# Attention stage of a three-stage kernel rebuilt: scores by row groups, output scaling on GpSimd, squares summed in PSUM, norms of two batches in later steps

## The diff under test

The scores of a pair are no longer 6 matmuls against queries padded with zeros (128 rows, 192 columns) but 12 matmuls of 64 rows and 96 columns, one head each, on the head's rows; the padding and its memsets are gone. ScalarE copies the outputs out of PSUM, and GpSimd multiplies them by the decay in place. Squares are summed over pairs in PSUM by matmuls with 32 columns of ones, a quarter of the positions to each group of 32 partitions, so that root and reciprocal take 144 elements per partition instead of 576; matmuls with `pick` spread the result to all partitions, and the norm reads it from PSUM. The preparation of tile 0 and unit 0 is spread over more pairs, tile 1 is prepared at the end and in step 0, unit 1 is prepared in step 1, and the norms of batches 2 and 3 move to steps 3 and 5. `xr` has four buffers instead of two, key buffers are three instead of two.

In the diff, `NK` is 3, `Q4` is 144, and `N_INIT` is 8 instead of 11. Not shown are the memory map, the split of VectorE's helpers into single operations, and the spread of its tile and unit sums over the pairs 9 to 15.

```diff
-        b_sc, b_kv, b_ob, b_ss = bank[0:3], bank[3], bank[4:6], pair[R]
+
+        b_sc, b_ob, b_kv, b_ss = pair[0:2], pair[2], bank[6], bank[7]
...
-                b, p, i = u // NP, u % NP, u % 2
-                if u > 1:
-                    sp.wait_ge(s_sc, NG * (u - 1))
+                b, p, i = u // NP, u % NP, u % NK
+                if u >= NK:
+                    sp.wait_ge(s_sc, 2 * (u - NK + 1))
                 sp.dma_start(a_k[:, i, :], kT[b, p]).then_inc(d_k[i], 16)
                 if u > 3:
-                    sp.wait_ge(s_ob, 2 * (u - 3))
-                for h in range(2):
-                    rows = slice(HD * h, HD * h + HD)
-                    sp.dma_start(a_q[rows, p, h, :, :].rearrange("p c t -> p (c t)"),
-                                 qT[b, p, rows, :]).then_inc(d_q[p], 16)
+                    sp.wait_ge(s_ob, u - 3)
+                sp.dma_start(a_q[:, p, :, :].rearrange("p c t -> p (c t)"), qT[b, p]).then_inc(d_q[p], 16)
...
-                if u == 6:
+                if u == 11:
                     load_unit(0)
...
+                pe.wait_ge(d_k[i], 16 * (u // NK + 1))
+                for hf in range(2):
+                    if u:
+                        pe.wait_ge(s_mask, 2 * (u - 1) + hf + 1)
+                    for c in range(3 * hf, 3 * hf + 3):
+                        for h in range(2):
+                            rows = slice(HD * h, HD * h + HD)
+                            mm = pe.matmul(b_sc[hf][0:C, h, (c % 3) * C:(c % 3 + 1) * C],
+                                           a_k[rows, i, c * C:(c + 1) * C], a_q[rows, p, c, :],
+                                           start=True, stop=True)
+                    mm.then_inc(s_sc, 1)
+
...
+            def outputs(u):
+
                 p, i = u % NP, u % 2
-                pe.wait_ge(s_mask, NG * (u + 1))
+                pe.wait_ge(s_mask, 2 * (u + 1))
                 pe.wait_ge(s_st, (NC - 2) * (u + 1))
...
+                    pe.wait_ge(s_ev, u)
+                for c in range(NC):
+                    for h in range(2):
+                        rows = slice(HD * h, HD * h + HD)
+                        pe.matmul(b_ob[rows, c // 3, (c % 3) * C:(c % 3 + 1) * C],
+                                  a_v[0:C, p, c, rows], a_r[0:C, i, c, h, :],
+                                  start=c % 3 == 0, stop=c == 0, skip_group_check=True)
+                for c in range(1, NC):
+                    for h in range(2):
+                        rows = slice(HD * h, HD * h + HD)
+                        mm = pe.matmul(b_ob[rows, c // 3, (c % 3) * C:(c % 3 + 1) * C],
+                                       a_S[rows, i, c - 1, :], a_q[rows, p, c, :],
+                                       start=False, stop=True, skip_group_check=True)
+                mm.then_inc(s_ob, 1)
+
+            def squares(b):
+
                 if b == 0:
                     pe.wait_ge(s_init, N_INIT)
-                pe.wait_ge(s_add, 2 * (b + 1))
-                if b:
-                    pe.wait_ge(s_rms, b)
-                for th in range(2):
-                    mm = pe.matmul(b_ss[:, th, 0:HALF], ones[:, :], sq[:, 0, th * HALF:(th + 1) * HALF],
+                elif b < 3:
+                    pe.wait_ge(s_xn, 2 * KB * b)
+                for p in range(NP):
+                    pe.wait_ge(s_sq, NP * b + p + 1)
+                    for j in range(4):
+                        mm = pe.matmul(b_ss[32 * j:32 * j + 32, 0:Q4], ones[:, :], sq[:, p, j * Q4:(j + 1) * Q4],
+                                       start=p == 0, stop=p == NP - 1, skip_group_check=True)
+                mm.then_inc(s_ss, 1)
...
+            def spread(b, o, quarters):
+
+                pe.wait_ge(s_ri, b + 1)
+                for n, j in enumerate(quarters):
+                    mm = pe.matmul(o[:, n * Q4:(n + 1) * Q4], pick[:, j, :], rinv[b][:, :],
                                    start=True, stop=True)
-                mm.then_inc(s_ss, 1)
-
-            front(0)
-            for u in range(1, NA):
-                front(u)
-                back(u - 1)
-                if u > NP and u % NP == 1:
-                    sum_squares(u // NP - 1)
-            back(NA - 1)
+                mm.then_inc(s_bc, 1)
...
+            for u in range(NA):
+                scores(u)
+                if u in (6, 10, 14):
+                    squares(u // NP - 1)
+                if u in (7, 8, 11, 12):
+                    spread_half(u // 4 - 1 - (u % 4 == 0), int(u % 4 == 0))
+                states(u)
+                if u:
+                    outputs(u - 1)
+            outputs(NA - 1)
 
...
                 product(g, 0)
+                if g in NORM_AT:
+
+                    pe.wait_ge(s_d, 4 * g)
+                    for th in range(2):
...
@@ -577,7 +603,10 @@
...
                 elif g != GB:
                     pe.wait_ge(s_d, 4 * g)
                 product(g, 6)
...
+            def attended(u):
+                b, p = u // NP, u % NP
+                act.wait_ge(s_ob, u + 1)
+                act.activation(xr[b][:, p, :].rearrange("p (h t) -> p h t", h=2), b_ob[:, :, 0:HALF],
+                               ACT.Copy).then_inc(s_ev, 1)
...
             def square(u):
                 b, p = u // NP, u % NP
-                act.wait_ge(s_ev, 2 * (u + 1))
+                act.wait_ge(s_x, u + 1)
                 if b and p == 0:
                     act.wait_ge(s_ss, b)
-                act.activation(sq[:, p, :], xr[b % 2][:, p, :], ACT.Square).then_inc(s_sq, 1)
+                act.activation(sq[:, p, :], xr[b][:, p, :], ACT.Square).then_inc(s_sq, 1)
...
-                act.activation(rinv[b % 2][:, :, :], b_ss[:, :, 0:HALF], ACT.Sqrt, bias=eps_s[:, 0:1],
+                act.activation(rinv[b][:, :], b_ss[:, 0:Q4], ACT.Sqrt, bias=eps_s[:, 0:1],
                                scale=1.0 / DM).then_inc(s_rms, 1)
...
+            decayed(0)
             for u in range(NA):
-                front(u)
+                first_state(u)
+                if u + 1 < NA:
+                    decayed(u + 1)
+                if u:
+                    attended(u - 1)
                 if u > 1:
                     square(u - 2)
-                if u > NP and u % NP == 2:
+                if u >= NP + 2 and u % NP == 2:
                     root(u // NP - 1)
...
+                if g:
+                    silu(g - 1)
+                else:
+                    for i in range(4):
+                        tile_hi(1, i)
+                    root(NB - 1)
+                copy(g, 2)
...
-            def front(u):
+            def masked(u):
                 p, i = u % NP, u % 2
-                for g in range(NG):
-                    dve.wait_ge(s_sc, NG * u + g + 1)
-                    if g == 0 and u > 1:
-                        dve.wait_ge(s_ob, 2 * (u - 1))
-                    m = mask_s[0:C, 2 * p:2 * p + 2, :].rearrange("s h t -> s (h t)")
-                    m = m.unsqueeze(1).to_broadcast([C, 2, 2 * C])
+                for hf in range(2):
+                    dve.wait_ge(s_sc, 2 * u + hf + 1)
...
                     dve.tensor_tensor(
-                        a_r[0:C, i, 2 * g:2 * g + 2, :, :].rearrange("s c h t -> s c (h t)"),
-                        b_sc[g][0:C, 0:4 * C].rearrange("s (c x) -> s c x", c=2), m,
+                        a_r[0:C, i, 3 * hf:3 * hf + 3, :, :],
+                        b_sc[hf][0:C, :, 0:HALF].rearrange("s h (c t) -> s c h t", c=3), m,
                         ALU.mult).then_inc(s_mask, 1)
...
-            def back(u):
...
-                for hf in range(2):
-                    dve.wait_ge(s_ob, 2 * u + hf + 1)
-                    dve.tensor_tensor(
-                        xr[b % 2][:, p, hf * HALF:(hf + 1) * HALF].rearrange("p (c t) -> p c t", c=NC // 2),
-                        b_ob[hf][:, 0:HALF].rearrange("p (c t) -> p c t", c=NC // 2),
-                        qdec_s[:, p, :].unsqueeze(1).to_broadcast([P, NC // 2, C]),
-                        ALU.mult).then_inc(s_ev, 1)
-
-            def add_squares(b):
-                dve.wait_ge(s_sq, NP * (b + 1))
-                dve.tensor_tensor(sq[:, 0:2, :], sq[:, 0:2, :], sq[:, 2:4, :], ALU.add).then_inc(s_add, 1)
-                dve.wait_ge(s_add, 2 * b + 1)
-                dve.tensor_tensor(sq[:, 0, :], sq[:, 0, :], sq[:, 1, :], ALU.add).then_inc(s_add, 1)
+            def inverse(b):
+                dve.wait_ge(s_rms, b + 1)
+                dve.reciprocal(rinv[b][:, :], rinv[b][:, :]).then_inc(s_ri, 1)
+
+            def norm_half(b, th):
+                dve.wait_ge(s_bc, 2 * b + th + 1)
+                for k in range(KB):
+                    x = xr[b][:, k, th * HALF:(th + 1) * HALF]
...
             def norm(b):
-                dve.wait_ge(s_rms, b + 1)
...
+                dve.wait_ge(s_bc, 2 * b + 2)
                 for k in range(KB):
-                    dve.scalar_tensor_tensor(out=xr[b % 2][:, k, :], in0=xr[b % 2][:, k, :],
```

(175 more changed lines are left out.)

160 lines of the change are left out of this document (69 added, 91 removed).

## The program it belongs to

```python
scores = scale * np.matmul(q, k.transpose(0, 1, 3, 2))
Dmat = np.where(rel >= 0, gamma[:, None, None] ** rel[None, :, :], 0.0)
attn = np.matmul(scores * Dmat[None, :, :, :], v)
x = attn.transpose(0, 2, 1, 3).reshape(B * S, H * D)
xn = x / np.sqrt(np.mean(x * x, axis=-1, keepdims=True) + 1e-06) * rms_g
g = xn @ w_gate
y = (g * (1.0 / (1.0 + np.exp(-g))) * (xn @ w_val)) @ w_out
h = y @ w_in
out = np.where(h >= 1.0, h, np.where(h <= -1.0, 0.0, (h + 1.0) ** 2 / 4.0)) @ moe2_w_out
```

## Where the time went without the edit

| what | us |
|---|---|
| time, median of 3 runs | 1008.75 |
| the profiled execution's own time | 1007.9 |
| its span | 1006.1 |
| busy TensorE matmul / VectorE / ScalarE / GpSimd | 920.4 / 548.5 / 397.7 / 309.3 |
| chain of waits: first key-value products | at 10.27 |
| first product of the next stage (step 0) starts | at 124.9 |
| TensorE busy in 125 to 150, 150 to 175, 175 to 200 | 21.38, 23.16, 21.00 of 25 each |
| TensorE busy in 200 to 225 | 24.89 of 25 |
| matmul records in these four stretches | 135, 172, 135, 187 |

### One profiled run, no edit

How to read it: one execution, slowest core, us unless ns; L and a number is a source line. 1 busy time by engine, 2 the same in 40 slices (tenths; PEclk the granted TensorE clock), 3 DMA queues, 4 the chain that set the end, 5 groups by cost and what they waited for, 6 DMA issues and landing times.

```text
span 1006.1 us, 15838 instructions
## 1 busy us (share of the span) xinstructions
PE 920.4 (91%) x6608; PEld 866.5 (86%) x6608; DVE 548.5 (55%) x652; ACT 397.7 (40%) x604; POOL 309.3 (31%) x196
## 2 busy tenths in 40 slices
PE   7866788899989999999999998897898899999998
PEld 6755688899979999999999998896898878888887
DVE  6789639555596464442212468789987842222220
ACT  2434343454456455522202345554556621221220
POOL 0014033155436546300000527455586800000000
PEclk9978889899989999999999999997899999999999
DMA  8944212222322632544216244343264754434430
GB/s 244 251 111 115 68 42 89 90 90 90 103 77 90 215 113 91 189 127 156 95 45 230 98 160 136 122 136 105 100 238 136 230 152 141 121 105 132 129 105 32
DMA packets 129878, 128.14 MB, mean 127 GB/s; under 512 B 5936, under 2 KB 100272, under 8 KB 129808
## 3 DMA queue, kind: packets, MB, share of 16 engines
q1 hardware_dynamic: 129808, 127.14, 40.7%
HBM read 84.65 MB, written 42.47 MB: 126 GB/s over the span
## 4 chain that ended last, share of the span: by engine, by line
PE 65%; DVE 15%; SPq 7%; DMA 4%; issue 4%; ACT 4%; POOL 1%; ACTq 0%; DVEq 0%
PE pair L518 9%; PE pair L520 8%; PE pair L519 8%; PE pair L642 7%; PE pair L644 7%; PE pair L643 7%; SPq L287 6%; PE pair L611 5%; PE pair L613 5%; PE pair L612 5%; PE pair L452 3%; DMA wt<-wC 2%; DMA wt<-wB 2%; DVE cb L1109 2%; DVE xr L949 2%
## 5 line engine op out<-in xcount | busy, mean ns | idle before, releaser
L518 PE MATMUL pair<-xc,wc 128*128 128x288 f32 x1120 | 343.3, 306 | 41.3 <-ACT cp L736 26.7
L519 PE MATMUL pair<-xc,wc 128*128 128x288 f32 x1120 | 338.4, 302 | 0.0
L520 PE MATMUL pair<-xc,wc 128*128 128x288 f32 x1120 | 337.4, 301 | 0.0
L1168 POOL TENSOR_TENSOR wc<-wt,wc 128x512 fp32r<-128x512 f32 x140 | 223.2, 1629 | 344.1 <-DVE wt L966 330.3
L518 PEld LDWEIGHTS pair<-xc,wc 128*128 128x128 f32 x1120 | 218.0, 195 | 48.9 <-ACT cp L736 23.7
L520 PEld LDWEIGHTS pair<-xc,wc 128*128 128x128 f32 x1120 | 218.5, 195 | 0.0
L519 PEld LDWEIGHTS pair<-xc,wc 128*128 128x128 f32 x1120 | 218.4, 195 | 0.1
L736 ACT ACTIVATE cp<-pair 128x576 f32<-128x576 f32 x160 | 103.5, 647 | 196.5 <-PE pair L520 178.0
L642 PE MATMUL pair<-wq,bv 128*128 128x512 f32 x288 | 113.4, 394 | 4.7 <-DVE bv L1116 4.6
L611 PE MATMUL pair<-av,wo 128*128 128x288 f32 x384 | 114.5, 298 | 1.9 <-DVE av L1046 1.9
L612 PE MATMUL pair<-av,wo 128*128 128x288 f32 x384 | 113.9, 297 | 0.0
(11 more groups left out here) (71 smaller groups left out, 1099.8 us busy)
## 6 DMA issues: line engine op xcount, KB each, us to landing
b_scratch<-cb SPq DMA_DIRECT2D x16, 1152.0 KB, 5.1
bv_r<-b_scratch SPq DMA_DIRECT2D x18, 1024.0 KB, 5.8
a_scratch<-cb SPq DMA_DIRECT2D x24, 576.0 KB, 2.9
av_r<-a_scratch SPq DMA_DIRECT2D x8, 1728.0 KB, 8.2
wt<-wB SPq DMA_DIRECT2D x72, 128.0 KB, 2.8
wt<-wC SPq DMA_DIRECT2D x48, 128.0 KB, 3.3
a_k<-kT SPq DMA_DIRECT2D x16, 288.0 KB, 3.8
a_q<-qT SPq DMA_DIRECT2D x32, 144.0 KB, 3.9
```

The source lines that it names most:

```text
L518: pe.matmul(o, wh, xh, start=FIRST[i] and j == 0, stop=False, skip_group_check=True)
L519: pe.matmul(o, wh, xl, start=False, stop=False, skip_group_check=True)
L520: mm = pe.matmul(o, wl, xh, start=False, stop=j == 1, skip_group_check=True)
L1168: pool.tensor_tensor(wc[un % 2][:, i, 1, :, :, :], wt[un % 2][:, i, 1, :, :, :], wc[un % 2][:, i, 0, :, :, :].bitcast(F32), ALU.subtract). ...
```

## Measured

The edit saved 3.0% of the run time.

The kernel takes 978.7 us (median of 4 runs, 973.25 to 982.22), against 1008.17 us before in the same comparison: ratio 0.970, 95% interval 0.965 to 0.976. The profiled execution took 981.37 us, its span is 979.6 us.

The account below looks back on a forecast made before the run. The prediction took TensorE, then VectorE, to bound the attention stage, with loads as floor: 16 pairs at 5.4 us put step 0 near 98, 27 us earlier; plus 5 us in later steps gives 977 us, range 964 to 993.

Parts of the forecast that it names:

- VectorE was the limit, and its relief is the main cause: Later attention stage: VectorE busy 23.17 of 25 us; the change takes some 25 us off it until step 0.
- The sum: Whole kernel: 27 us from the attention stage plus 5 us from the steps after it, 32 us, so 977 us.
- TensorE as the limit of the first pairs: Start of the attention stage: TensorE limits, pairs 4.69 us apart, 2.12 of them scores, DMA engines already 94% busy.
- The breaking up of clumps and moved work: Attention stage: TensorE waited 18.4 us for masks behind clumps of norm and sum work; the change breaks the clumps up.
- The shorter scores: Attention stage: if two row groups overlap, scores fall from 2.1 to 1.1 us a pair.
- The floor of the loads: Attention stage: 1.13 MB a pair at 250 GB/s is 4.5 us, the least per pair; 5.4 expected on average.
- GpSimd: Attention stage: GpSimd gets 16 multiplications of about 1.57 us, 25 us on an idle engine; some contention stays.
- The steps after the stage: Steps after attention lose some 15 us; short reciprocals and later norms give back perhaps 5, including some 2 us blocked in steps 3 and 5.

Follow-up runs that it names:

- the repeated one: The kernel after the change, run again unchanged beside two other kernels on the same chip: 976.35 us, ratio 0.969 to the kernel before.
- early norms: The kernel after the change with the norms of batches 2 and 3 made in steps 1 and 2 instead of 3 and 5: 980.72 us, ratio 0.977.

## Review

### Why the prediction was right, and where it was not

The forecast was 977 us (964 to 993), 32 us less than before, with the gain in the attention stage; measured were 978.7, 29.5 us less. The main cause is that VectorE has less to do in the attention stage. With its old work put back the kernel keeps 12 of the 30 us (ratio to the kernel before 0.988 instead of 0.970).

**VectorE was the limit, and its relief is the main cause: right.** The forecast took some 25 us off VectorE before the first product of the next stage, and expected 27 us of time. The trace shows 30.9 us less VectorE work there (94.45 to 63.57), TensorE's 18.4 us of waits for masks gone, and that first product 22.1 us earlier (124.9 to 102.8). The three items that the forecast named, output scaling, reciprocals and additions of squares, make 23.5 of the 30.9 us; the memsets of the padding (4.4) and shorter norms and masks (4.8) make the rest, less 1.8 us that came on top. Putting the output scaling, the reciprocal's length and the additions of squares back on VectorE, 22.3 us of work, moved the ratio from 0.970 to 0.988, which is 18 us of the 30 (7 us either way by the intervals), with the first product at 114.4 us. That run also lengthened the path to each norm, so load and path are not told apart.

**The sum: one slip.** 16 pairs at 5.4 us are 86 us, and from the start at 10 us they end at 96, not at the 98 that the forecast went on with. The gain by its own terms would be 34 us and the time 975.

**TensorE as the limit of the first pairs: not borne out.** Between 12 and 50 us the kernel got no further than before (output products of 6 pairs against 7), although each pair's scores had become 0.93 us shorter, and with the padded scores put back it made 6 pairs too. The DMA engines were busy for 0.94 to 1.02 of that stretch in all these traces. So the loads set the pace there, as the forecast suspected when it wrote that they do not shrink; no run with smaller loads tested it. All of the gain in the attention stage came after 50 us, where VectorE was the limit.

**The breaking up of clumps and moved work: open.** With VectorE's old work back and the preparation of the second tile back inside the attention stage the ratio was 0.993, against 0.988 with VectorE's work alone; with the second tile alone moved back it was 0.973, against 0.969 and 0.970. So that move is worth about 0.3 to 0.5% by the middles, and neither difference is clear of the intervals. With both back some 7 us of gain are left (0.7%), about what the norms of the last two batches cost when moved back alone (0.977 against 0.970); the sum of all three was not run. The breaking up of the clumps inside the stage, the third key buffer and the squares summed in PSUM were not tried by themselves.

**The shorter scores: length right, reason and value wrong.** The forecast had scores fall from 2.1 to 1.1 us a pair if two row groups overlap, and they fell from 2.12 to 1.19. But with the matmuls issued three by three on the same rows, instead of alternating, they took 1.44 us. So alternating brought 0.25 of the 0.93 us; why the rest came is not shown. The Trainium skill, "TensorE: Matmul & The Clock Gate", section "Why this matters for your kernels", says that matmuls with few rows run concurrently when each is in a row group of its own; the traces agree with it only for those 0.25 us, at two groups of 64 rows. What the page cannot give is whether the time is on the path. The forecast counted the shorter scores as part of the way to its 5.4 us a pair. With the old padded scores put back alone, 14.9 us more of TensorE work at full clock, the kernel took 977.73 us against 976.35 beside it, ratios 0.970 and 0.969. With the shorter scores TensorE waited more, and its granted clock between 12 and 100 us was 0.92 to 0.93 instead of 1.00 in those two traces; that the waits brought the clock down is likely, but was not tested.

**The floor of the loads: right over the stage, too simple for one pair.** "The pair cannot go below" 4.5 us was 1.13 MB at 250 GB/s. Pairs followed each other 3.89 us apart where loads had run ahead. The average from the second pair's scores to the first product of the next stage is near the forecast of 5.4, (102.8 − 12.17) / 16 = 5.66 us in that trace and 5.44 in the repeated one; the forecast start of 98 us lies inside the 94.0 to 102.8 us that the same attention code gave in three traces.

**GpSimd: right.** Its multiplications take 23.8 us (forecast 25) on an engine that idled. Contention was there but small in sum. VectorE's tile sums, both inputs in SBUF, take 0.75 us alone and up to 1.82 us beside GpSimd, which makes some 4.4 of the 63.57 us (an estimate from their counts and mean times). The norm shows it best. With both inputs in SBUF, before the change, four multiplications took 3.02 us with GpSimd idle and 6.83 us beside it (chain of waits of the kernel before):

```profile
48.20 3.02 DVE xr L949 x4
...
82.83 6.83 DVE xr L949 x4
```

Now that one input comes from PSUM they take 2.99 us with GpSimd idle, and 2.98 us beside it in the run with early norms. The Trainium skill, "GPSIMD Engine Reference", section "1. Specifications", says that GpSimd's SBUF interfaces are shared with VectorE and that instructions with two SBUF inputs contend; the traces agree with it.

**The steps after the stage: block right, gain not clear.** The norm was to hold up the last product by some 2 us in each of two steps: the trace shows 4.3 us in two waits. The expected 5 us of gain are 3.0 (302.2 to 299.2 us of steps), and the same steps took 296.5 to 303.2 us in nine traces, so even these are within the spread. The first 100 us gained 71 matmul records, some 9.5 us at 7.5 records a microsecond, and later steps gave most of it back; why was not tried. With the norms in the steps 1 and 2 the block was 7.9 us and these 100 us held 656 records, against 690 to 706 in nine traces with the later norms and 626 before the change. So the later norms bring some 5 us there (estimated from the records); on the whole kernel they show only in the ratios' middles, 0.977 against 0.970.

### What to carry to other kernels

Find the engine that the others wait for in each stretch of the stage, and take work off that one. Halving the matmuls of a stage bought nothing measurable here, where the loads set the pace first and VectorE later. Put one part back at a time to learn what a bundle is worth, and look in the trace whether the edit put the cost back at all, as reordering the row groups did not. A load in the chain of waits need not have stopped the engine that matters: look at that engine's own waits. Judge a stage's length from more than one trace: here the same code varied by 9 us.

### What the runs showed of the hardware

- Score matmuls of 64 rows and 96 columns take 60 ns a record even when three in a row use the same row group (1.44 us for 24), while the padded ones of 128 rows and 192 columns take 177 ns, 88 ns for 96 columns. Alternating row groups gives 50 ns.
- Four VectorE multiplications of 128 x 576 float32 with two SBUF inputs took 3.02 us with GpSimd idle and 6.83 us beside it (kernel before). With one input in PSUM they took 2.99 us with GpSimd idle (kernel after) and 2.98 us beside it (early norms).
- TensorE paused for 2.75 and 2.16 us between two matmuls of the same group, with nothing in the profile to wait for, in the kernel after and in its repetition; with the same attention code and early norms the longest pause was 0.6 us. After the two pauses the same scores took 2.17 instead of 1.19 us, the lower clock level. With the padded scores alone put back the longest was 0.3 us and the clock is 1.00 from 12 to 100 us. What causes the pauses stays open.
- The repeated runs of one kernel differ with the granted clock: 973.25 us at 0.979 and 982.22 us at 0.969, both of the kernel after.
